# Attention scores: the first two tiles of a head in one bank, a fixed bank for every group, turn 3 ahead of the fourth scores

## The edit

Groups 0 and 1 now share banks 0 and 1: group 0 writes columns 0 to 191, group 1 writes 256 columns from column 192. Group 2 takes banks 2 and 3, group 3 banks 0 and 1, group 4 banks 2 and 3, in every pair. VectorE starts no shift of a pair before the scores of tiles 0 to 3 are all done. The waits of the score groups on the shifts follow the new banks: group 0 waits for the shift of tile 7 of the pair before, group 2 for that of its tile 8, group 3 for tiles 0 to 3 of its own pair, group 4 for tiles 4 and 5; group 1 has none. Turn 3 of the pair before is issued ahead of the fourth scores instead of behind them. In pair 0 the shift of tile 3 comes ahead of the last split of q and k.

```diff
--- before.py
+++ after.py
@@ -31,6 +31,7 @@
 QA = 2 * P
 QB = SEQ - QA
 HP = P // 2
+SECOND_AT = 3 * HP
 NPAIRS = BATCH * DC
 TAIL = 2 * NFULL
 TILES = TAIL + 1
@@ -550,14 +551,18 @@
 
             return 2 * (p - 1) + (1 if entry == "first" else 2)
 
-        def score_bank(p, g):
-
-            return 2 * ((GROUPS * p + g) % 2)
-
-        def score_view(p, s):
-            bank = score_bank(p, s // 2)
+        def score_bank(g):
+
+            return (0, 0, 2, 0, 2)[g]
+
+        def score_at(g):
+
+            return SECOND_AT if g == 1 else 0
+
+        def score_view(s):
+            bank, at = score_bank(s // 2), score_at(s // 2)
             if s < TAIL:
-                return as_scores(banks[:, bank + s % 2, 0:WIDTH[s // 2]], s)
+                return as_scores(banks[:, bank + s % 2, at:at + WIDTH[s // 2]], s)
             return banks[:, bank:bank + 2, 0:HALF]
 
         def as_scores(ap, s):
@@ -1304,7 +1309,7 @@
                     dve.wait_ge(cum_taken, 5)
                 else:
                     dve.wait_ge(cum_t_in[p % 2], 32 * (p // 2 + p % 2))
-                dve.wait_ge(scored, TILES * p + s + 1)
+                dve.wait_ge(scored, TILES * p + max(s + 1, 4))
                 if p > 0:
                     dve.wait_ge(transposed, TURN[p - 1, turn_of_tile(s)] + 1)
                 width = WIDTH[s // 2] if s < TAIL else SEQ
@@ -1316,7 +1321,7 @@
                     decay = cum_b[:, p % 2, s % 2, CUM_OF[s // 2], :]
                 dve.nop(nofuse=True)
                 nc.vector.tensor_tensor_reduce(
-                    out=as_scores(probs[s][:, 0:width], s), in0=score_view(p, s),
+                    out=as_scores(probs[s][:, 0:width], s), in0=score_view(s),
                     in1=decay, scale=-1.0 / SCALE, scalar=BIG,
                     op0=ALU.add, op1=ALU.min, accum_out=row_min[:, s:s + 1]).then_inc(shifted, 1)
 
@@ -1447,12 +1452,11 @@
             nc.vector.tensor_scalar(zeros[:, :], sums, -SCALE, None, ALU.mult).then_inc(scaled, 1)
             first_low(0)
             first_low(1)
-            for r in range(3):
+            for r in range(4):
                 shift(0, r)
             dve.wait_ge(first_hi, 3)
             nc.vector.tensor_tensor(qk_lo[:, 0, REST_AT:], qk_raw[:, REST_AT:], f32(qk_hi[:, 0, REST_AT:]),
                                     ALU.subtract).then_inc(qk_split, 1)
-            shift(0, 3)
             for p in range(NPAIRS + 1):
                 here = p < NPAIRS
                 if p > 0:
@@ -1717,25 +1721,28 @@
                     pe.wait_ge(qk_split, p + 1)
                 if p == 0 and g == NFULL:
                     pe.wait_ge(consts_made, 3)
-                if GROUPS * p + g >= 2:
-                    pair, group = divmod(GROUPS * p + g - 2, GROUPS)
-                    pe.wait_ge(shifted, TILES * pair + min(2 * group + 2, TILES))
-                bank = score_bank(p, g)
+                if g == 0 and p > 0:
+                    pe.wait_ge(shifted, TILES * (p - 1) + TAIL)
+                elif g == 2 and p > 0:
+                    pe.wait_ge(shifted, TILES * p)
+                elif g > 2:
+                    pe.wait_ge(shifted, TILES * p + (4, 6)[g - 3])
+                bank, at = score_bank(g), score_at(g)
                 hi, lo = qk_hi[:, b, :], qk_lo[:, b, :]
                 if g < NFULL:
-                    cols = max(WIDTH[g], 192)
+                    cols = max(WIDTH[g], SECOND_AT)
                     query = slice(Q_AT + P * g, Q_AT + P * (g + 1))
                     keys = slice(K_AT, K_AT + cols)
                     for n, (q, k) in enumerate(((hi, hi), (lo, hi), (hi, lo))):
                         for hh in range(2):
                             head = slice(hh * DH, (hh + 1) * DH)
-                            last = nc.tensor.matmul(banks[:, bank + hh, 0:cols], q[head, query], k[head, keys],
+                            last = nc.tensor.matmul(banks[:, bank + hh, at:at + cols], q[head, query], k[head, keys],
                                                     start=(n == 0), stop=(n == 2 and p > 0))
                             if n == 2 and p > 0:
                                 last.then_inc(scored, 1)
                     if p == 0:
                         for hh in range(2):
-                            nc.tensor.matmul(banks[:, bank + hh, P * g:P * (g + 1)], ident_bf, mask_bf[:, :],
+                            nc.tensor.matmul(banks[:, bank + hh, at + P * g:at + P * (g + 1)], ident_bf, mask_bf[:, :],
                                              start=False, stop=True).then_inc(scored, 1)
                 else:
                     query = slice(REST_AT, REST_AT + 2 * REST)
@@ -1870,8 +1877,8 @@
                 scores(p, 1)
                 turn(p - 1, 2)
                 scores(p, 2)
+                turn(p - 1, 3)
                 scores(p, 3)
-                turn(p - 1, 3)
                 turn(p - 1, "rest")
                 if p in MEAN_PAIRS:
                     first_mean(MEAN_PAIRS.index(p), 0)
```

## The computation

```python
def _attn_ref(q, k, v, f):                       # 4 batches, 8 heads, 576 rows, 64 wide
    scores = scale * np.matmul(q, k.transpose(0, 1, 3, 2))
    cum = np.cumsum(np.log(np.clip(f, 0.0001, 1.0)), axis=-1)
    decay = cum[:, :, :, None] - cum[:, :, None, :]
    scores = np.where(causal, -1000000000.0, scores + decay)
    scores = scores - np.max(scores, axis=-1, keepdims=True)
    attn = np.exp(scores)
    attn = attn / (np.sum(attn, axis=-1, keepdims=True) + 1e-09)
    return np.matmul(attn, v)

x = _attn_ref(q, k, v, f)                        # laid out as 2304 tokens x 512
x = x / sqrt(mean(x * x) + 1e-6) * rms_g
x = (silu(x @ w_gate) * (x @ w_val)) @ w_out     # 512 -> 1536 -> 512
h = x @ w_in                                     # 512 -> 2048
out = (h * sigmoid(h)) @ w_out2                  # 2048 -> 512
```

## The kernel as it stood

| | before |
|---|---|
| time, median of 3 runs | 963.4 us (963.26 to 963.43) |
| time of the profiled execution | 963.13 us, span 961.4 us |
| PE busy | 949.7 us, 99% of the span |
| DVE busy | 638.1 us, 66% |
| ACT busy | 447.6 us, 47% |
| DVE busy from 60 to 70 us | 8.84 of 10 us |
| DVE busy from 160 to 170 us | 4.71 of 10 us |
| granted clock of PE | 1.00 in every stretch |

### Profiler output for the unedited kernel

One profiled execution on the slowest core, in us unless ns is written; L12 is line 12 of the kernel. 1 busy time (PEld: TensorE's weight loads), 2 busy tenths in 40 slices (PEclk: granted clock), 3 DMA queues, 4 the chain that ended last, 5 costly groups with the idle time before them and its releaser, 6 DMA issues.

```text
span 961.4 us, 17024 instructions
## 1 busy us (share of the span) xinstructions
PE 949.7 (99%) x6207; PEld 879.4 (91%) x6207; DVE 638.1 (66%) x1227; ACT 447.6 (47%) x988; POOL 336.2 (35%) x306
## 2 busy tenths in 40 slices
PE   8999999999999999999999999999999999999998
PEld 5777777999999999999999999989899898898996
DVE  7899896878677796886963896506837068370541
ACT  7888987344443344343332452514516155161441
POOL 6688785116015534343351351121211202113022
PEclk9999999999999999999999999999999999999999
DMA  7877775687357567576676674451464505734112
GB/s 206 256 213 213 202 186 168 255 292 285 140 199 281 229 254 256 208 260 253 232 264 228 252 269 181 186 208 34 175 252 176 199 20 197 262 155 164 77 43 89
DMA packets 74146, 192.72 MB, mean 200 GB/s; under 512 B 8464, under 2 KB 38928, under 8 KB 67920
## 3 DMA queue, kind: packets, MB, share of 16 engines
q1 hardware_dynamic: 74064, 191.64, 56.7%
HBM read 150.12 MB, written 41.49 MB: 199 GB/s over the span
## 4 chain that ended last, share of the span: by engine, by line
PE 84%; DVE 1%; issue 0%; ACT 0%; DVEq 0%
PE banks L1888 21%; PE banks L1890 21%; PE banks L1889 21%; PE banks L2020 7%; PE banks L2021 7%; PE banks L2019 7%; PE banks L1830 1%; PE banks L1797 0%; PE banks L1732 0%; DVE scratch L1580 0%; PE banks L1810 0%; DVE x_sb L1381 0%; PE banks L1745 0%; DVE probs L1318 0%; DVE pta L1330 0%
## 5 line engine op out<-in xcount | busy, mean ns | idle before, releaser
L1888 PE MATMUL banks<-xb,wu 128*128 128x384 f32 x864 | 289.0, 334 | 0.0
L1890 PE MATMUL banks<-xb,wu 128*128 128x384 f32 x864 | 288.7, 334 | 0.0
L1889 PE MATMUL banks<-xb,wu 128*128 128x384 f32 x864 | 288.6, 334 | 0.0
L867 POOL TENSOR_TENSOR wd<-stage_d,wd 128x512 fp32r<-128x512 f32 x84 | 119.2, 1425 | 468.9 <-ACT wd L1081 468.9
L1888 PEld LDWEIGHTS banks<-xb,wu 128*128 128x128 f32 x864 | 162.2, 188 | 0.4
L1889 PEld LDWEIGHTS banks<-xb,wu 128*128 128x128 f32 x864 | 162.2, 188 | 0.2
L1890 PEld LDWEIGHTS banks<-xb,wu 128*128 128x128 f32 x864 | 162.2, 188 | 0.0
L1165 ACT ACTIVATE scratch<-scratch 128x384 f32<-128x384 f32 x144 | 75.3, 523 | 113.2 <-DVE scratch L1538 51.4
L1174 ACT ACTIVATE hid_main<-scratch 128x384 fp32r<-128x384 f32 x144 | 72.2, 517 | 117.6 <-DVE scratch L1580 117.6
L1081 ACT ACTIVATE wd<-stage_d 128x512 fp32r<-128x512 f32 x84 | 51.6, 630 | 141.0 <-PE banks L2021 100.3
L1587 DVE TENSOR_TENSOR hid_main<-scratch,hid_main 128x384 fp32r<-128x384 f32 x144 | 88.3, 627 | 40.6 <-ACT hid_main L1174 36.3
(11 more groups left out here) (184 smaller groups left out, 1648.8 us busy)
## 6 DMA issues: line engine op xcount, KB each, us to landing
wu<-kept SPq DMA_DIRECT2D x48, 1792.0 KB, 9.8
stage_d<-w SPq DMA_DIRECT2D x84, 256.0 KB, 3.0
kept<-ws SPq DMA_DIRECT2D x14, 1024.0 KB, 5.2
kept<-wu SPq DMA_DIRECT2D x12, 768.0 KB, 4.0
cum_b<-cum_dram SPq DMA_DIRECT2D x30, 256.0 KB, 4.2
kept<-xb SPq DMA_DIRECT2D x6, 1024.0 KB, 5.1
kept<-ws SPq DMA_DIRECT2D x8, 768.0 KB, 6.6
v_sb<-v_p SPq DMA_DIRECT2D x16, 320.0 KB, 3.5
```

What stands on the lines that cost most here:

```text
L867: nc.gpsimd.tensor_tensor(wd[:, d % 2, 1, :], stage_d[:, d % 2, :], f32(wd[:, d % 2, 0, :]), ALU.subtract).then_inc(wd_split, 1)
L1888: nc.tensor.matmul(dst, w_hi_part, m_hi, start=start, stop=False)
L1889: nc.tensor.matmul(dst, w_hi_part, m_lo, start=False, stop=False)
L1890: return nc.tensor.matmul(dst, w_lo_part, m_hi, start=False, stop=stop)
```

## Forecast, written ahead of the run

The prediction took a ring of VectorE and TensorE in attention as the bound, 8.90 us a pair growing to 9.19. Ten pairs at +0.29 (+2.9) less 0.4 elsewhere: 963.4 + 2.5 = 965.9 us, range 963.0 to 968.0.

## On the chip

Change in run time: +0.18%.

| | before | changed |
|---|---|---|
| time, median of 20 runs each | 963.33 us (962.27 to 964.65) | 964.99 us (964.08 to 966.09) |
| ratio to before | 1 | 1.0018, 95% interval 1.0011 to 1.0024 |
| span of the profiled execution | 961.4 us | 962.7 us |
| DVE busy from 60 to 70 us | 8.84 us | 8.68 us |

A forecast was written before the change was run, and what follows sets the result against it.

The forecast's parts named there:

- +0.29 us in each of ten pairs: Attention: ten of fifteen pairs lengthen from 8.90 to 9.19 us by VectorE's later first shift, +2.9 us in all.
- -0.1 in some others: Attention: three to five pairs where ScalarE is late each get 0.1 us shorter, -0.4 us in all.
- ring of VectorE and TensorE: Attention: VectorE's shifts and copies, then TensorE's row factors to next scores, close after 8.90 us, 9.19 with the change.
- ordinary pair: Pair of heads where VectorE runs from first shift to last copy without marked idle time; ten of fifteen, +0.29 us each.
- The delay: VectorE's first shift waits for all four scores, starting near 62.06 instead of 61.76 us, 0.30 later.
- turn 3's new place gives nothing in an ordinary pair: Turn 3 ahead of the fourth scores: no gain counted in the 9.19 us of a pair without marked VectorE idle time.
- the other kind of pair: Pair with ScalarE late: turn 3 fills TensorE's 0.38 us wait, VectorE's copies come perhaps 0.15 earlier; -0.1 us each.
- VectorE's chain from the first shift to the last copy (4.08 us): VectorE's part of the attention loop, 61.76 to 65.84, taken as having no idle time.
- In a pair where ScalarE is late: VectorE waits 0.27 us before its third shift anyway, so the later first shift costs little; three to five pairs, -0.1 each.
- the looser bank waits: TensorE's score groups wait for other shifts under the new banks; claimed to give nothing in a pair without marked VectorE idle time.

## Looking back

### Why the prediction was right in direction and high by 0.9 us

The forecast was 965.9 us in a range from 963.0 to 968.0, from +0.29 us in each of ten pairs and -0.1 in some others. Measured were 964.99 us, +1.66 us against the +2.5 forecast. Pairs are counted from 0 here, and a pair's period is the time from its first shift to that of the next pair.

**The main cause.** As two tiles of a head share a bank, VectorE now holds its first shift until the scores of all four tiles are written. With this wait alone, banks and order untouched, the kernel took 1.0048 (1.0035 to 1.0061) of the time before: 4.6 us, nearly three times the measured loss. With turn 3, the transposes of the fourth tiles, ahead of the fourth scores and nothing else changed, it took 961.69 us, 1.3 us less than before; with both together 966.01, and with the whole change 964.99. So the loss is the wait, and the turn's new place pays part of it back. The last 1.0 us, from 966.01 to 964.99, is not settled: the intervals of the two overlap, 0.4 us of it shows in two pairs, from TensorE's looser waits on the shifts (below), and the trace of the slower kernel has a gap of TensorE of 1.07 us in pair 3, of unknown cause, that the changed kernel's has not.

**That the first shift is on a ring of VectorE and TensorE which sets the period,** so that its delay lengthens every ordinary pair, was right. The delay was sized at 0.30 us and is 0.43 in pair 6 (62.19 against 61.76): it was worked out from the end of the scores plus 0.05 us, and the shift starts 0.15 to 0.18 us after that end.

**That turn 3's new place gives nothing in an ordinary pair** is a step that failed. The forecast kept its gain for the other kind of pair and took VectorE's chain from the first shift to the last copy (4.08 us) as free of waits, since no idle time was marked. The chain held one: the copy of turn 3 waited for TensorE, and started 0.70 us after the shift before it in pair 4, where the plain sequence is 0.48. With turn 3 moved it starts at 0.48. In the pairs 3, 4 and 12, the loss is +0.07, +0.17 and +0.10 us and not 0.29. The ring of pair 4 is 3.95 us (first shift at 43.84 to row factors at 47.79) + 4.91 (from there to the end of the next scores at 52.70) + 0.17 (to the next first shift at 52.87) = 9.03. With the wait alone, without this gain, it is 9.27.

**A second ring was missed.** Pairs 5 to 7 lose 0.38 to 0.44 us each, more than the 0.29 forecast. From the timeline of pair 6 of the changed kernel: VectorE's reciprocal at 62.69, GpSimd's factors at 62.96 and squares until 65.19 + 1.42 = 66.61; VectorE's rounding of q and k, begun at 66.02 beside them, ends only at 67.29; GpSimd's split from 67.38 to 70.31; the next scores at 70.36; the first shift at 71.48 and the next reciprocal 0.50 later, at 71.98. That is a loop of 9.29 us. Before, it was closed too (8.88 to 8.91 us; the scores began 0.09 us after the split was done), so turn 3 alone gained nothing there, and the wait's whole delay went in. With GpSimd's squares put behind its split the three pairs took 0.68 us less in the trace; that this reaches the time is not shown (965.11 us against 965.37).

**The rounding is stretched by GpSimd.** It takes 0.82 us with GpSimd idle, 1.27 and 1.39 us beside the squares, and it ends 0.68 us after the GpSimd instruction that runs at its start in each of three cases (66.61 and 67.29; 57.30 and 57.98; 94.74 and 95.42). The Trainium skill, on its page "SBUF — State Buffer", section "SBUF: two separate sides", says that VectorE in a two-port mode and GpSimd hold a pair of ports by turns, each for a whole instruction. The trace agrees: of the 0.82 us that the rounding takes alone, 0.68 come once GpSimd's instruction is through. That it is the ports is argued from this, and no run separates it from another cause.

**"In a pair where ScalarE is late"** is another step that failed. In pair 11 VectorE waits 0.27 us before its third shift; the forecast took this as a wait for ScalarE, which would swallow the delay of the first shift, and gave three to five such pairs -0.1 us each. But ScalarE's row sum was through 0.72 us before that pair's first shift, and 1.08 us before it in the changed kernel. The wait stands behind the first shift and moves along with it: the third shift comes 0.97 to 0.99 us after the first in every kernel, and the wait is 0.25 to 0.28 us, put down to issue, for a reason that stays open. So it swallows nothing. Pair 11 costs 0.18 us (9.41 against 9.23): 0.40 for the wait alone (9.63) less 0.22 for turn 3 alone (9.01), like an ordinary pair.

**What gave time back elsewhere** was not in the forecast. Pairs 8 and 10 give 0.06 and 0.04 us. Pairs 13 and 14, after which VectorE comes late to the next first shift by itself, so that the wait is free, give 0.22 and 0.24, and with turn 3 alone they gain the same (0.24 and 0.25). Pairs 0 to 2 give 0.59 in the profiled execution, but they vary between executions of one kernel (below), and nothing can be said on them.

**Luck in the number.** In the two profiled executions eight pairs cost 2.05 us, where ten had been taken to cost 2.9. The rest came to -0.10 (pairs 8 and 10), -0.46 (13 and 14), -0.59 (0 to 2) and +0.34 (the first shift of pair 0, which starts later), where -0.4 had been taken. That makes +1.24 us against the +2.5 forecast. A delay sized too low and a ring left out stood against a gain of turn 3 left out, and the nearness of 965.9 to 964.99 owes something to that.

**The banks.** The kernel with VectorE's wait and turn 3's new place, on the old banks, was 1.0030 of the kernel before, the whole change 1.0018 and, measured again, 1.0023, with intervals that overlap. So no cost of the banks shows beyond the wait, and whether they give something is left open by the times. The forecast had the looser bank waits give nothing in an ordinary pair, and this held: pairs 4 to 7, 9, 11 and 12 are within 0.02 us with old and new banks. In pairs 8 and 10 they give 0.21 and 0.22 us in the traces, since the third scores no longer wait for shifts of their own pair and start 0.41 us after the first shift in place of 0.64. The kernel with the new banks and without VectorE's wait was not run: in it TensorE would write the scores of tiles 2 and 3 into the bank in which VectorE reads tile 0 or 1. The Trainium skill, page "PSUM — Partial Sum Buffer", section "PSUM bank collisions raise a hardware error", states that two engines collide at different addresses too, in the same bank and the same 32 partitions; no run here shows it. Nor was a shorter wait run: tile 0 shares its bank with tile 2 alone, so three of the four scores would be enough for the first shift.

### What to carry to other kernels

Where two results share a bank and the reader of the first is made to wait for the writer of the second, price this delay on the reader's chain, from the start that its instruction really has behind such a wait, before the sharing. A chain without marked idle time can hold waits of 0.1 to 0.2 us; compare the distance of two starts with that of the same instruction elsewhere. A wait put down to issue names no engine: look when each suspected engine was through before a gain is built on it. And ask for each pair or step which ring closes last: a gain of 0.2 us counted in the pairs bound by VectorE and TensorE, and was nothing where GpSimd's split closed the ring.

### What the runs showed of the hardware

The first 35 us differ between executions of the same kernel. In the second profile of the changed kernel the first shift of pair 2 starts at 27.59 us, in the first at 25.10. The stretches show the granted clock (stretch, its length, busy us of PE, PEld, DVE, ACT and POOL with instruction counts, PEclk, DMA share, GB/s), of the second profile and then of the first:

```profile
0.00:15.00 15.00, 12.53 (x86) 7.41 (x86) 10.68 (x34) 10.41 (x27) 9.83 (x19) 1.00 0.50 145
15.00:28.00 13.00, 10.83 (x131) 8.86 (x131) 8.43 (x29) 8.68 (x30) 8.08 (x18) 0.87 1.07 292
```

```profile
15.00:28.00 13.00, 11.84 (x166) 9.64 (x166) 10.83 (x41) 11.09 (x39) 9.19 (x20) 1.00 1.09 311
```

In the stretch from 15 to 28 us the mean of the granted clock is 0.87 in the one and 1.00 in the other. Cut finer, TensorE was busy 0.49 us between 17 and 18 us and 0.14 us between 18 and 19 us in the one, where the clock is 1.00 and then 0.95, and from 19 to 22 us it is 0.50, the lower of the two levels (1.2 GHz); TensorE was busy all of these 3 us, and from 24 us on the clock is back at 1.00. In the other TensorE was busy 0.99 and 0.85 us between 17 and 19 us, and the clock stayed full. A pair of score matmuls of 512 columns there and the same in pair 6 of the other execution:

```profile
19.46 0.63 PE L1739 MATMUL banks<-qk_hi,qk_lo 64*128 64x512 f32 x2
```

```profile
63.98 0.43 PE L1739 MATMUL banks<-qk_hi,qk_lo 64*128 64x512 f32 x2
```

0.63 us at the lower level against 0.43 at the full one (2.4 GHz). The first shift of pair 3 starts at 36.63 us in the one execution and at 34.80 in the other, 1.83 us apart. This is as large as the effect studied, and why medians of 5 to 20 runs and the periods from pair 4 on were compared here.
